# The last layer of a two-MLP chain done for two token blocks at a time, in seven block products

**Profile.** The page is one execution under the profiler, slowest core; times in us unless marked ns, Lnnn a source line. Parts: engine busy times, 40 slices in busy tenths (PEclk is TensorE's granted clock), DMA queues, the critical chain, the costliest instruction groups (busy, mean ns, idle before and its releaser), DMA issues.

```text
span 1250.8 us, 16109 instructions
## 1 busy us (share of the span) xinstructions
PE 1235.3 (99%) x5888; PEld 1005.2 (80%) x5888; DVE 666.4 (53%) x1098; ACT 468.1 (37%) x782; POOL 107.0 (9%) x167
## 2 busy tenths in 40 slices
PE   8989999999999999999999999999999999999998
PEld 5767777777878788988888888888888888888887
DVE  5656445465766753465545554446444565445333
ACT  6753434332332321244433433334433343333221
POOL 0000000034455450000000000000000000000000
PEclk9999999999999999999999999999999999999999
DMA  9975353546666531635543154440544504442043
GB/s 313 307 225 170 125 165 110 164 130 199 211 219 197 187 107 68 236 118 168 176 120 126 40 170 119 125 153 1 183 121 126 177 1 151 123 129 69 34 135 118
DMA packets 113702, 181.84 MB, mean 145 GB/s; under 512 B 16097, under 2 KB 42721, under 8 KB 111585
## 3 DMA queue, kind: packets, MB, share of 16 engines
q1 hardware_dynamic: 96032, 163.88, 41.5%
q10 hardware_dynamic: 17600, 17.04, 3.9%
HBM read 129.50 MB, written 51.38 MB: 145 GB/s over the span
## 4 chain that ended last, share of the span: by engine, by line
PE 97%; DMA 1%; DVE 1%; ACT 0%; SPq 0%; issue 0%; ACTq 0%; DVEq 0%
PE acc L1417 30%; PE acc L1306 15%; PE ab L1318 15%; PE ab L1410 14%; PE att L1410 10%; PE acc L1291 3%; PE att L1261 2%; PE ab L1328 2%; PE ab L1507 2%; PE att L1243 1%; PE att L1252 1%; PE att L1225 1%; PE ab L1225 1%; DMA raw_p<-in_w 1%; PE att L1267 0%; DMA stT<-in_state_t 0%
## 5 line engine op out<-in xcount | busy, mean ns | idle before, releaser
L1417 PE MATMUL acc<-wbig,mid 128*128 128x512 f32 x1632 | 391.5, 389 | 0.9 <-DVE mid L1119 0.9
L1417 PEld LDWEIGHTS acc<-wbig,mid 128*128 128x128 f32 x1632 | 305.3, 188 | 64.5 <-DVE mid L1119 1.9
L1306 PE MATMUL acc<-mid,wb 128*128 128x512 f32 (+1 forms) x864 | 200.4, 381 | 0.0
L1318 PE MATMUL ab<-at,sw 128*128 128x512 f32 x768 | 197.2, 400 | 0.0
L1410 PE MATMUL ab<-xc,ring 128*128 128x512 f32 x768 | 194.4, 389 | 0.9 <-ACT x2a L872 0.9
L1306 PEld LDWEIGHTS acc<-mid,wb 128*128 128x128 f32 x864 | 154.4, 188 | 30.7 <-issue 1.8
L1318 PEld LDWEIGHTS ab<-at,sw 128*128 128x128 f32 x768 | 140.4, 189 | 42.8 <-issue 15.5
L1410 PEld LDWEIGHTS ab<-xc,ring 128*128 128x128 f32 x768 | 144.0, 188 | 31.1 <-ACT x2a L872 1.3
L1410 PE MATMUL att<-xc,ring 128*128 128x512 f32 x576 | 146.1, 389 | 0.0
L1410 PEld LDWEIGHTS att<-xc,ring 128*128 128x128 f32 x576 | 108.1, 188 | 22.4
L1040 DVE TENSOR_TENSOR left<-left,ab 128x512 f32<-128x512 f32 (+1 forms) x72 | 47.3, 657 | 139.3 <-PE ab L1318 124.9
(11 more groups left out here) (118 smaller groups left out, 1214.5 us busy)
## 6 DMA issues: line engine op xcount, KB each, us to landing
ring<-combos SPq DMA_DIRECT2D x256, 256.0 KB, 2.7
combos<-comb_out SPq DMA_DIRECT2D x16, 1024.0 KB, 4.7
raw<-sw_scratch SPq DMA_DIRECT2D x232, 64.0 KB, 2.0
sw_scratch<-stage_a ACTq DMA_DIRECT2D x39, 256.0 KB, 3.9
xT<-in_x_t SPq DMA_DIRECT2D x8, 1024.0 KB, 6.9
xR<-in_x SPq DMA_DIRECT2D x8, 1024.0 KB, 5.7
x_scratch<-ystage SPq DMA_DIRECT2D x8, 1024.0 KB, 4.2
out<-ystage SPq DMA_DIRECT2D x8, 1024.0 KB, 4.7
```

What stands on the lines that cost most here:

```text
L1306: last = pe.matmul(acc[:, o, 0:cols], w, r, start=m == 0 and i == 0, stop=m == MA - 1 and i == 2)
L1318: last = pe.matmul(bank, w, r, start=g == 0 and i == 0, stop=g == G - 1 and i == 2)
L1417: last = pe.matmul(acc[:, o, :], w, r, start=begin and nth == 0, stop=end and nth == 2)
```

**Timings so far.**

- time, median of 3 (range): 1257.61 us (1254.58 to 1257.94)
- profiled execution: time / span: 1252.92 us / 1250.8 us
- PE busy / PEld busy: 1235.3 us (99%) x5888 / 1005.2 us (80%)
- DVE / ACT / POOL busy: 666.4 us (53%) / 468.1 us (37%) / 107.0 us (9%)
- layer 5 matmuls (L1417): x1632, 391.5 us
- layer 4 matmuls of the pairs (L1410): x768, 194.4 us and x576, 146.1 us
- DMA: 181.84 MB, mean 145 GB/s
- chain that ended last: PE 97%, DMA 1%, DVE 1%
- granted TensorE clock, mean: 0.998

**Computes.**

```python
a = x @ w1                     # 512 -> 1024
b = x @ w2
x = (a * b @ w3) @ w_out       # -> 512
h = x @ w_in                   # 512 -> 2048   ("layer 4")
g = h * np.clip(h + 3.0, 0.0, 6.0) / 6.0
return g @ w_out2              # 2048 -> 512   ("layer 5", the last)
```

**Patch.** Layer 5 of a pair becomes seven block products too. All of layer 4's output of a pair is kept in SBUF (`g11`, `g12`, `g21`, `g22`); Pool forms the combinations of it between products (`t_add`), and those of the next pair's input (`x_add`), which DVE made before. ACT and DVE split each operand into one of four slots. Pool makes the combinations of `w_out2` too (16 units in place of 8), which then come from DRAM through the same ring, now of 16 pages of 256 KB; `w_out2` is no longer resident, and the tail's two layers read their weights through the ring as well. A matmul of a pair's layer 5 has 256 columns in place of 512. Layer 5 follows all eight windows of layer 4.

```diff
-        combos_dram = nc.dram_tensor("combos", (MA, 8, P, UNIT), F32, kind="Internal").ap()
+        combos_dram = nc.dram_tensor("combos", (2 * MA, 8, P, UNIT), F32, kind="Internal").ap()
...
+        STREAM = []
+        for q in range(PAIRS):
+            STREAM += [("in", q, m, i) for m in range(MA) for i in range(7)]
+            STREAM += [("out", q, i, k) for i in range(7) for k in range(MA)]
+        ahead = [("tail_in", 0, c, two) for c in range(2) for two in range(2)]
+        STREAM[-2:] = ahead + STREAM[-2:]
+        for c in range(2, MB + 2):
+            if c < MB:
+                STREAM += [("tail_in", 0, c, two) for two in range(2)]
+            STREAM += [("tail_out", 0, c - 2, two) for two in range(2)]
...
@@ sync @@
+            def load_page(s):
+                if s >= RING:
+                    sp.wait_ge(used, s - RING + 1)
+                sp.dma_start(ring_out[s % RING].rearrange("p x c -> p (x c)").bitcast(F32),
+                             page_source(s)).then_inc(ring_full[s % RING], DMA)
...
+                load_page(s)
+                if q == 0 and (kind == "in" and two in (0, 2, 4) or kind == "out" and one == 0 and two < 2):
+                    prepare(n)
+                    n += 1
...
+                    if s == after("out", p, 5, 4) + RING:
+                        store_second(p)
+                    if s == after("out", p, 6, 7) + RING + 2:
+                        store_first(p)
@@ gpsimd @@
+            def t_add(q, which, k):
+                n = 4 * MA * q + MA * which + k
+                if which == 0:
+                    pool.wait_ge(g_mul, 4 * first_of(q, k) + 3)
+                if n > 0:
+                    pool.wait_ge(t_sum, n)
+                dst, one, two = ((g11, g12, g11), (g11, g22, g11), (g12, g22, g12),
+                                 (g11, g21, g11))[which]
+                pool.wait_ge(slot_lo, OUTS * q + (0, 1, 1, 2)[which] * MA + k + 1)
+                pool.tensor_tensor(dst[:, k], one[:, k], two[:, k], ALU.subtract).then_inc(t_sum, 1)
...
+            for q in range(PAIRS):
+                for which in range(4):
+                    for k in range(MA):
+                        t_add(q, which, k)
+                        if q < PAIRS - 1:
+                            for nth, place_ in enumerate(((1, 3), (2, 3), (3, 3), (3, 7))):
+                                if (which, k) == place_:
+                                    x_add(q + 1, nth)
@@ tensor @@
-            def second(slot, c, o, begin, end, tokens=KC):
-                for nth, (w, r) in enumerate(split3(mid[:, slot], wbig[:, c], slice(o * P, (o + 1) * P))):
-                    last = pe.matmul(acc[:, o, :], w, r, start=begin and nth == 0, stop=end and nth == 2)
...
+            def out_product(q, i, k):
+                e = OUTS * q + MA * i + k
+                which, fresh = PRODUCTS[i]
+                s = POS["out", q, i, k]
+                banks = 0 if which == "x" else 2
+                pe.wait_ge(ring_full[s % RING], DMA * (s // RING + 1))
+                pe.wait_ge(slot_lo, e + 1)
+                for o in range(KC):
+                    dst = acc[:, banks + o // 2, o % 2 * 2 * P:(o % 2 + 1) * 2 * P]
+                    for nth, (w, r) in enumerate(split3(slot[e % SLOTS], ring_out[s % RING],
+                                                        slice(o * P, (o + 1) * P))):
+                        last = pe.matmul(dst, w, r, start=fresh and k == 0 and o % 2 == 0 and nth == 0,
+                                         stop=k == MA - 1 and nth == 2, skip_group_check=True)
+                last.then_inc(used, 1)
...
@@ tensor, the order of the last stage @@
-                    if m > 0:
-                        fresh_half(q, m - 1, 0, (0, 1))
                     pe.wait_ge(part_copied, 4 * n + 1)
-                    product(n, 2)
+                    product(q, m, 2)
...
-                for half in range(2):
-                    fresh_half(q, MA - 1, half, range(KC))
-                for j in range(MB):
-                    pe.wait_ge(g_lo, split_count(q, MA, j + 1))
-                    for o in range(KC):
-                        if j == 0:
-                            acc_free(2 * q, o)
-                        second(j % 2, OUT_UNITS[j], o, j == 0, j == MB - 1)
+                for i in range(7):
+                    out_bank_free(q, i)
+                    for k in range(MA):
+                        if q == PAIRS - 1 and i == 6 and k == MA - 2:
+                            tail_in(0)
+                            tail_in(1)
+                        out_product(q, i, k)
+            for c in range(2, MB + 2):
+                if c < MB:
+                    tail_in(c)
+                tail_out(c - 2)
```

More of the change, by code:

```diff
@@ L142, in attention_mlp_kernel @@
+        x2a = sb("x2a", [P, KC, UNIT], at=place["raw"])
         x2b = sb("x2b", [P, KC, UNIT], at=place["stage_a"])
         part = [x2a, x2b]
[L146 to L159, removed]
+        keep = sb("keep", [P, 4, MA, UNIT], at=place["wbig"])
+        g11, g12, g21, g22 = (keep[:, i] for i in range(4))
+        g_tail = sb("g_tail", [P, 2, UNIT], at=place["wbig"] + 24 * PAGE)
@@ new lines, in attention_mlp_kernel @@
+        RING = 16
+        ring_at = [place["sc"], place["at"] + 4 * KB, place["at"], place["sreadT"]] \
+            + [place["wb"] + 4 * KB * i for i in range(4)]
+        ring_two = [sb(f"ring{r}", [P, 2, 2, 2 * P], F32R, at=ring_at[r]) for r in range(RING // 2)]
+        ring_out = [ring_two[r // 2][:, r % 2] for r in range(RING)]
+        ring_in = [page.rearrange("p x (k c) -> p x k c", c=P) for page in ring_out]
+        y_u = sb("y_u", [P, KC, UNIT], at=place["wb"] + 16 * KB)
+        p5c = sb("p5c", [P, KC, 2 * P], at=place["wb"] + 24 * KB)
@@ L160, in attention_mlp_kernel @@
+        SLOTS = 4
+        slot = [sb(f"slot{i}", [P, 2, UNIT], F32R, at=at_)
+                for i, at_ in enumerate((place["mid"], place["mid"] + 4 * KB,
+                                         place["wb"] + 28 * KB, place["left"]))]
+        assert place["stT"] == place["stage_a"] + 6 * KB and place["st1"] - place["stage_b"] == 4 * KB
+        assert place["xR"] - place["xT"] == 8 * KB and place["left"] - place["raw"] == 8 * KB
         st0 = at[:, 1, 0]
@@ L205, in attention_mlp_kernel @@
         comb_lo = sem("comb_lo")
-        combos_stored = sem("combos_stored")
-        ring_full = [sem(f"ring_full{r}") for r in range(14)]
-        wo_full = [sem(f"wo_full{r}") for r in range(RAW)]
+        combos_stored = [sem("combos_stored0"), sem("combos_stored1")]
+        ring_full = [sem(f"ring_full{r}") for r in range(16)]
         x_hi = sem("x_hi")
@@ L291, in attention_mlp_kernel @@
         NREST = len(REST)
-        OUT_UNITS = [m + MA * half for m in range(MA) for half in range(2)]
         PAIRS = B // 2
[L296 to L300, removed]
+        PRODUCTS = (("x", True), ("z", True), ("x", False), ("z", False),
+                    ("x", False), ("y", True), ("x", False))
@@ new lines, in attention_mlp_kernel, with after, page_source @@
+        POS = {what: n for n, what in enumerate(STREAM)}
+        assert all(POS["tail_out", 0, c, 0] % 2 == 0 for c in range(MB))
+        def after(*what):
+            return POS[what] + 1
+        def page_source(s):
+            kind, q, one, two = STREAM[s]
+            if kind == "in":
+                return combos_dram[one, PAGE_OF[two]]
+            if kind == "out":
+                return combos_dram[MA + two, PAGE_OF[one]]
+            if kind == "tail_in":
+                return combos_dram[one // 2, ((A11, A12), (A21, A22))[one % 2][two]]
+            return combos_dram[MA + one // 2, ((A11, A21), (A12, A22))[one % 2][two]]
@@ L303, in first_of, with slot_free @@
+        OUTS = 7 * MA
+        def slot_free(e):
+            e -= SLOTS
+            if e >= OUTS * PAIRS:
+                return after("tail_out", 0, e - OUTS * PAIRS, 1)
+            return after("out", e // OUTS, e % OUTS // MA, e % MA) if e >= 0 else 0
         def first_of(q, m):
             return MA * q + m
[L306 to L310, removed]
@@ L485, in _, with load_unit, prepare @@
                 load_w(w)
-            def load_win(m):
+            def load_unit(v):
                 for half in range(2):
[L489 to L504, removed]
-                        if m > 0:
[L506 to L511, removed]
+                    if v < MA:
+                        cols = slice((v + MA * half) * P, (v + MA * half + 1) * P)
+                        src = w_in.rearrange("(k p) n -> p k n", p=P)[:, :, cols]
+                        dst = comb_in[:, half].rearrange("p h (k c) -> p (h k) c", c=P)
+                    else:
+                        row = (v - MA + MA * half) * P
+                        src = w_out2[row:row + P, :]
+                        dst = comb_in[:, half].rearrange("p h c -> p (h c)")
+                    sp.dma_start(dst, src).then_inc(win_in, DMA)
+            def prepare(n):
```

(181 more changed lines are left out.)

481 lines of the change are left out of this document (196 added, 285 removed).

**Estimate beforehand.** The prediction took TensorE to bound the last stage, by number of matmuls times their spacing. From 1257.6 us it took 25.6 us for matmuls and added 4 us for stalls: 1236 us, range 1228 to 1249.

**After the run.** Slower: a run takes 3.2% more time than it did.

The changed kernel takes 1297.07 us (median of 4, 1296.43 to 1298.79) against 1256.91 us (median of 4) for the one before: ratio 1.0324, 95% interval 1.0305 to 1.0343. It is 40 us slower where 21.6 us less was forecast (1257.6 to 1236 us), and lies outside the range. The profiled execution took 1296.43 us, its span is 1294.6 us.

A forecast was written before the change was run, and what follows sets the result against it.

The forecast's parts named there:

- ACT needs 0.63 us and DVE 0.69 us, four slots ahead: Last stage, layer 5: operands are made within the 1.44 us a weight page lasts, so other engines should stay off the path.
- the 1.8 us forecast: Last stage: a Pool `t_add` of 512 perhaps takes 1.8 us; 32 and the input's sums, about 70 us, fit into 80.
- The rival that the prediction named: Layer 5: Pool's adds, over 2 us beside DVE, delay operands and input; TensorE waits 8 us or more per pair; about 1265 us; slower: 0.10.
- The matmuls' sum: Layer 5: 384 matmuls of 512 columns, 87.0 us, become 672 of 256, 80.6 us; 25.6 us saved over four pairs.
- The ring running low in the first pair: First pair: Pool still makes weight combinations, SyncE waits for it and may run the page ring low, about 1 us.
- A stall of 2 to 4 us in the tail: Tail: reading 1 MB per 2.8 us with a 1 MB store between stalls 2 to 4 us despite sixteen pages of lead.
- The 320 GB/s taken for a ceiling: Weight ring: 320 GB/s was the rate reached; layer 5 needs about 190 GB/s, the tail more than 320.

**Why the prediction was wrong.**

**The main cause.** Layer 5 in seven block products needs sums of its operands, and the change gave them to Pool. Pool's add and VectorE's making of an operand each read two tensors of SBUF, and the two engines then take turns: VectorE's operation goes from 0.69 us to 1.72 us beside the adds, up to 2.9 us beside the wider sums of the next input, while TensorE uses an operand up in 1.44 us. By the changed kernel's trace, no operation of the 106 that Pool leaves alone took over 0.695 us, and 111 of the 118 that Pool's overlap took over 0.8 us. TensorE waits, part of the time runs at the lower clock behind such waits, and layer 5 of a pair takes 97.7 to 103.4 us (83.3 us in the last pair, which has no next input; 77.8 us undisturbed) in place of 80.6 us. About 6.6 us of the first pair's 22.8 us have another cause, its late input (below). With the same adds moved to VectorE, where each costs 0.69 us, and nothing left out, the kernel took 1241.96 us in place of 1297.07 us. With each add of layer 4's output on Pool replaced by a memset, which reads nothing, it took 1241.98 us, and VectorE's operation beside them 0.69 us.

**"ACT needs 0.63 us and DVE 0.69 us, four slots ahead": this step failed.** With it the prediction kept the other engines off the path, since TensorE uses an operand up in 1.44 us, and put the waits of layer 5 at nothing. The price of the operation was right for VectorE alone. Each engine was costed by itself, and it was asked only whether Pool would be in time, not what Pool does to VectorE. Pool was in time: the profile shows no operand waiting for a sum, and Pool itself stood 341 us waiting for VectorE's operands, most of it during layer 4. Its add was even cheaper than the 1.8 us forecast (1.27 us at the shortest, 1.60 us in the mean). But where two engines take turns, as here, their times must be added. By the durations, as an estimate: VectorE has per pair 56 operands x 0.69 + 7 rests of the input x 1.23 + 6 sums of results x 0.69 = 51 us; Pool has 32 x 1.27 + 4 x 2.84 = 52 us; 103 us, less what falls into layer 4's windows, against 80.6 us of matmuls. Four slots of lead do not help against a rate that is too low. The trace of the kernel before showed the sign, where Pool made weights (its timeline of DVE and of Pool):

```profile
348.76 1.23 DVE L355 TENSOR_TENSOR sw<-raw,sw 128x512 fp32r<-128x512 f32 x1
...
347.43 0.86 POOL L641 TENSOR_TENSOR comb<-comb_in 128x256 f32<-128x256 f32 x1 [10.50 <-DMA comb_in<-in_w_in]
348.25 1.19 POOL L642 TENSOR_TENSOR comb<-comb_in 128x256 f32<-128x256 f32 x1
```

The split of a weight, two inputs in SBUF and 0.69 us in the median, takes 1.23 us there; from 322 to 480 us, Pool's time, it takes 0.87 us in the mean (20.95 us for 24), and 0.72 us from 90 to 310 us (23.75 us for 33). The product of the first MLP, with one input in PSUM, is never over 0.69 us.

**The rival that the prediction named** had the right two engines: Pool's adds, slowed beside VectorE to over 2 us each, come late, TensorE waits 8 us or more per pair, 1265 us. It was wrong in direction. Both are slowed, Pool's add only from 1.27 to 1.6 us in the mean, and it is VectorE's slowing that TensorE feels. It was given too small a chance, and too few us.

**The matmuls' sum was right.** 384 matmuls of 512 columns at 0.227 us against 672 of 256 at 0.120 us, in each of four pairs, were to give 25.6 us. In the kernel with the adds on VectorE and twelve weight batches made earlier nearly every wait is gone; its last stage up to the tail, with the 24 matmuls of layer 5 that stand behind the tail's first products, takes 630.0 us against 655.7 us: 25.7 us. It took 1227.27 us in all, 2.3% less than the kernel before. Between the profiled executions (1252.92 and 1228.99 us) the difference is 23.9 us: besides the 25.7 us, the last stage begins 3.5 us later (its start lies anywhere from 544.1 to 550.5 us in the profiles) and the tail is 1.5 us shorter.

**The ring running low in the first pair, "about 1 us": too small.** It was 7.0 us, and the reason given, SyncE's waiting for Pool, was the wrong one. In that stretch the pages, the stores of weight combinations and the loads of new ones share the DMA engines, which were at a share of 0.94. With most of the late stores cut and all waits kept, the stretch took 78.6 us in place of 84.7. The same crowding brought the second pair's input late, which stopped ACT, then TensorE for 4.1 us, with a halved clock behind it; with the adds on VectorE this alone left the first pair's layer 5 at 87.2 us, and 80.9 us once the batches were made earlier.

**"A stall of 2 to 4 us in the tail": it did not come.** The 320 GB/s taken for a ceiling, one stretch's rate, were none. The tail's ring was fed at about 405 GB/s, and the tail was 1.5 us shorter than before.

**What to carry to other kernels.**

Before work is moved to Pool, look at what VectorE does at that time: if both read two tensors of SBUF, add their times, and let VectorE do the work itself when it is the faster of the two (0.69 against 1.27 us here). Check a free engine's effect on its neighbour in the trace by the spread of the neighbour's durations, minimum and maximum, not by the mean. And when a scheme saves matmuls by preparing weights, place the preparation where the DMA engines have room; here twelve batches of 512 KB, moved forward, were worth 10 to 15 us.

**What the runs showed of the hardware.**

- An operation of Pool that only writes SBUF (a memset of 955 ns) did not lengthen a VectorE operation with two SBUF inputs (0.69 us); one that reads two tensors did (1.72 us each, in turns).
- A matmul of 128x256 in fp32r, each with a weight load of its own, kept a spacing of 0.120 us over 672 in a row, at a granted clock of 1.00 with PEld busy all the time.
- One core alone moved 400 to 410 GB/s for most of 20 us, ring pages of 2 KB per partition from DRAM; a stretch of the kernel before had shown 320 GB/s at a share of 0.97, so the share did not tell the ceiling.
- In the changed kernel a wait of TensorE of 4.1 us ended at 650.2 us, and the granted clock stood at 0.50 from 650 to 655 us, the lower of its two levels, 1.2 GHz. Between 660 and 690 us, with single waits of 1.1 to 2.3 us, it stayed at 1.00; from 690 to 705 us, with two more waits of 2.2 and 2.1 us, it was 0.77 in the mean. A wait of 3.3 us in the third pair, ended at 1049.5 us, left it at 1.00: the length of one wait did not settle it.
